# Reordered prelude in front of an unchanged loop: linear attention, slot routing and an MLP on one core

**Profile.** How to read it: one execution, slowest core, us unless ns; L and a number is a source line. 1 busy time by engine, 2 the same in 40 slices (tenths; PEclk the granted TensorE clock), 3 DMA queues, 4 the chain that set the end, 5 groups by cost and what they waited for, 6 DMA issues and landing times.

```text
span 380.9 us, 13067 instructions
## 1 busy us (share of the span) xinstructions
PE 363.7 (95%) x5260; PEld 326.1 (86%) x5260; DVE 244.1 (64%) x445; ACT 204.3 (54%) x389; POOL 59.0 (15%) x81
## 2 busy tenths in 40 slices
PE   1698999999999999999999999999999999999996
PEld 1587888888886345899999999999999999999996
DVE  7656777777775813788765556665755666666662
ACT  3645566665552114877655556555555655565552
POOL 6635446454400400000000000000000000000000
PEclk9999999999999999999999999999999999999999
DMA  5927999999967999000020002000200020002002
GB/s 118 266 66 230 302 342 331 327 343 344 379 280 284 379 423 377 29 2 1 2 83 0 3 2 83 0 0 0 83 0 0 0 83 0 0 0 83 2 0 83
DMA packets 21781, 50.72 MB, mean 133 GB/s; under 512 B 3776, under 2 KB 14784, under 8 KB 21376
## 3 DMA queue, kind: packets, MB, share of 16 engines
q1 hardware_dynamic: 20928, 50.34, 38.6%
q10 hardware_dynamic: 832, 0.10, 0.2%
HBM read 45.71 MB, written 4.72 MB: 132 GB/s over the span
## 4 chain that ended last, share of the span: by engine, by line
PE 95%; DVE 2%; issue 2%; ACT 1%; DVEq 0%; ACTq 0%
PE out_ps L1268 51%; PE score_ps L993 6%; PE h_ps L1250 6%; PE y_ps L1025 4%; PE y_ps L1020 3%; PE turn_ps L984 3%; PE inc_ps L1003 3%; PE wide L1179 3%; PE wide L1204 3%; PE x_ps L1011 3%; PE inc_ps L1050 2%; PE out_ps L1287 2%; PE inc_ps L1056 1%; PE wide L1231 1%; PE wide L1191 1%
## 5 line engine op out<-in xcount | busy, mean ns | idle before, releaser
L1268 PE MATMUL out_ps<-w_lo,act_hi 128*128 128x384 f32 x372 | 125.0, 336 | 0.0
L1268 PE MATMUL out_ps<-w_hi,act_hi 128*128 128x384 f32 x372 | 124.6, 335 | 0.0
L1268 PE MATMUL out_ps<-w_hi,act_lo 128*128 128x384 f32 x372 | 124.3, 334 | 0.0
L952 DVE TENSOR_TENSOR act<-relu_h 128x512 f32<-128x512 f32 x96 | 66.4, 692 | 71.9 <-ACT relu_h L700 71.9
L700 ACT ACTIVATE relu_h<-h_ps 128x512 f32<-128x512 f32 x96 | 57.5, 599 | 87.2 <-PE h_ps L1250 87.2
L1268 PEld LDWEIGHTS out_ps<-w_lo,act_hi 128*128 128x128 f32 x372 | 69.8, 188 | 3.8
L1268 PEld LDWEIGHTS out_ps<-w_hi,act_lo 128*128 128x128 f32 x372 | 69.9, 188 | 0.0
L1268 PEld LDWEIGHTS out_ps<-w_hi,act_hi 128*128 128x128 f32 x372 | 69.8, 188 | 0.0
L957 DVE TENSOR_TENSOR act_lo<-act,act_hi 128x512 fp32r<-128x512 f32 x96 | 66.5, 692 | 4.6 <-ACT act_hi L703 1.0
L703 ACT ACTIVATE act_hi<-relu_h 128x512 fp32r<-128x512 f32 x96 | 60.9, 634 | 3.8
L1250 PE MATMUL h_ps<-mix_t,gin 128*128 (+1 forms) x96 | 37.2, 391 | 0.1
(11 more groups left out here) (180 smaller groups left out, 432.6 us busy)
## 6 DMA issues: line engine op xcount, KB each, us to landing
w_sb<-in_w SPq DMA_DIRECT2D x16, 768.0 KB, 6.7
w_room<-in_w SPq DMA_DIRECT2D x8, 768.0 KB, 8.8
rows_t<-in_rk_t SPq DMA_DIRECT2D x48, 96.0 KB, 4.8
vals<-in_rkv_n SPq DMA_DIRECT2D x24, 192.0 KB, 4.5
keys_in<-in_rkv_n SPq DMA_DIRECT2D x22, 192.0 KB, 5.2
out_dram<-y_sb SPq DMA_DIRECT2D x5, 768.0 KB, 3.6
w_early<-in_w SPq DMA_DIRECT2D x4, 768.0 KB, 9.3
w_w<-in_w SPq DMA_DIRECT2D x4, 768.0 KB, 7.2
```

The costliest lines, as they stand in the source:

```text
L952: nc.vector.tensor_tensor(act[f % 2][:, :], relu_h[f % 2][:, :], relu_h[f % 2][:, :], ALU.mult).then_inc(act_done, 1)
L1268: last = nc.tensor.matmul(out_ps[t][:, 0:DM], a[f % 4][:, tok], w[:, f], start=(f == 0 and i == 0), stop=(f == NF - 1 and i == 2))
```

**Starting point.**

| what | value |
|---|---|
| time, median of 3 runs | 383.66 us (382.96 to 383.74) |
| the profiled execution: its time, its span | 382.64 us, 380.9 us |
| TensorE matmul busy (PE) | 363.7 us, 95% of the span |
| TensorE weight load busy (PEld) | 326.1 us |
| VectorE (DVE), ScalarE (ACT), GpSimd (POOL) busy | 244.1, 204.3, 59.0 us |
| chain that ended last, by engine | PE 95%, DVE 2%, issue 2%, ACT 1% |

**Task.**

```python
for t in range(S):                                    # _attn_ref
    kt, vt, rt = (k[:, :, t], v[:, :, t], r[:, :, t])
    cur = np.einsum('bhd,bhe->bhde', u[None] * kt, vt)
    y[:, :, t] = np.einsum('bhd,bhde->bhe', rt, state + cur)
    state = w[None, :, :, None] * state + np.einsum('bhd,bhe->bhde', kt, vt)
...
logits = x @ phi                                      # _moe_ref, x = y by tokens
d = logits - logits.max(0, keepdims=True)
d = np.exp(d)
d /= d.sum(0, keepdims=True) + 1e-09
slot_input = d.T @ x
...
for e in range(E):
    h = np.maximum(slot_input[e] @ w1[e], 0.0)
    slot_out[e] = h @ w2[e]
...
c = logits - logits.max(1, keepdims=True)
c = np.exp(c)
c /= c.sum(1, keepdims=True) + 1e-09
return (c @ slot_out).astype(np.float32)
...
h = x @ w_in                                          # _moe2_ref
r = np.maximum(h, 0.0)
return ((r * r) @ w_out).astype(np.float32)
```

**Modification.** The loads of the first keys come ahead of the first queries; `u` is loaded by ScalarE's queue and `phi` by SyncE's. Some loads of the first two chunks wait for TensorE's progress (`score_mm`, `y_mm`). ScalarE's clears of `x_t` and `scores` come ahead of the powers, and it clears `x_sb`; GpSimd clears `phi_sb` and `state_a`, and `rows_t` later. The score, output and increment banks are written by identity matmuls on TensorE. The first scores are computed ahead of the second first-key transposes, and three memsets of VectorE go behind the first masks. The loop's bodies are not changed.

```diff
@@ SyncE
-            for half, rows in enumerate(HEAD_ROWS):
-                sp.dma_start(u_sb[rows, :], ...).then_inc(u_in, 16)
...
-            for hp in range(2):
-                load_rows(0, hp)
-                load_keys_first(hp)
-            for hp in range(HP):
-                load_rows(*later(0, hp, 2))
-                load_keys(*later(0, hp, 2))
-                load_vals(0, hp)
+            sp.wait_ge(keys_cleared, 1)
+            load_keys_first(0)
+            load_rows(0, 0)
+            load_vals(0, 0)
+            load_keys_first(1)
+            load_rows(0, 1)
+            load_keys(0, 2)
+            load_rows(0, 2)
+            load_vals(0, 1)
+            load_keys(0, 3)
+            sp.wait_ge(phi_cleared, 1)
+            for odd in range(2):
+                for half, rows in enumerate(HEAD_ROWS):
+                    sp.dma_start(phi_sb[odd][rows], ...).then_inc(phi_in, 16)
+            sp.wait_ge(score_mm, 2)
+            load_rows(0, 3)
+            load_vals(0, 2)
+            sp.wait_ge(y_mm, 1)
+            load_keys(1, 0)
+            load_rows(1, 0)
+            load_vals(0, 3)
+            load_keys(1, 1)
+            load_rows(1, 1)
@@ GpSimd
-            nc.gpsimd.memset(rows_t[32:64, 2:HP], 0.0).then_inc(rows_cleared_late, 1)
-            pool.wait_ge(rows_cleared_late, 1)
             chained(nc.gpsimd.memset(ident[:, :], 0.0))
...
+            for odd in range(2):
+                last = nc.gpsimd.memset(phi_sb[odd][:, :, :], 0.0)
+            last.then_inc(phi_cleared, 1)
...
+            nc.gpsimd.memset(rows_t[32:64, 2:HP], 0.0).then_inc(rows_cleared_late, 1)
+            pool.wait_ge(rows_cleared_late, 1)
+            nc.gpsimd.memset(state_a[:, :, :, :], 0.0).then_inc(x_cleared, 1)
@@ ScalarE
-            sc.wait_ge(cleared, 2)
-            for odd in range(2):
-                for half, rows in enumerate(HEAD_ROWS):
-                    sc.dma_start(phi_sb[odd][rows], ...).then_inc(phi_in, 16)
+            for half, rows in enumerate(HEAD_ROWS):
+                sc.dma_start(u_sb[rows, :], ...).then_inc(u_in, 16)
...
+            clear(x_t[:, :, :, :].rearrange("p a b t -> p (a b t)"), HP * B * P).then_inc(x_cleared, 1)
+            for i in range(2):
+                clear(scores[i][:, :, :, :].rearrange("p h b t -> p (h b t)"), BANK).then_inc(room_cleared, 1)
+            clear(x_sb[:, :, 0:DM], B * DM).then_inc(x_cleared, 1)
             sc.wait_ge(powers_mm, 1)
             nc.scalar.activation(powers_n[:, :, :]..., ACT.Copy).then_inc(powers_n_done, 1)
-            clear(y_ps[:, :], 2 * BANK).then_inc(ps_cleared, 1)
-            clear(inc_ps[:, :], 2 * BANK).then_inc(ps_cleared, 1)
-            for i in range(2):
-                clear(scores[i]..., BANK).then_inc(room_cleared, 1)
+            second_queries(0, 0)
             copy_first_keys(0)
-            second_queries(0, 0)
             second_queries(0, 1)
             copy_first_keys(1)
-            clear(x_t..., HP * B * P).then_inc(x_cleared, 1)
@@ VectorE
-            nc.vector.memset(rows_t[32:64, 0:2], 0.0)
-            nc.vector.memset(keys_first[32:64, :], 0.0).then_inc(rows_cleared, 1)
-            for odd in range(2):
-                last = nc.vector.memset(phi_sb[odd][:, :, :], 0.0)
-            last.then_inc(cleared, 1)
+            nc.vector.memset(keys_first[32:64, :], 0.0).then_inc(keys_cleared, 1)
+            nc.vector.memset(rows_t[32:64, 0:2], 0.0).then_inc(rows_cleared, 1)
...
+                if i == LOGS - 1:
+                    ve.wait_ge(u_in, 2 * 16)
+                    nc.vector.tensor_tensor(uw..., u_sb..., w_sb..., ALU.mult).then_inc(uw_done, 1)
...
-            nc.vector.memset(state_a[:, :, :, :], 0.0).then_inc(x_cleared, 1)
-            nc.vector.memset(x_sb[:, :, 0:DM], 0.0)
-            nc.vector.memset(x_sb[:, :, DM:XC], 1.0)
             for tile in (lg_sb, p_sb, disp):
                 nc.vector.memset(tile[:, :], 0.0)
-            nc.vector.memset(ones[:, :], 1.0)
-            nc.vector.memset(acc[:, :], 0.0)
-            nc.vector.memset(OLD_PEAK, FAR).then_inc(x_cleared, 1)
+            nc.vector.memset(x_sb[:, :, DM:XC], 1.0).then_inc(x_cleared, 1)
...
             mask_scores(0, 0)
+            nc.vector.memset(ones[:, :], 1.0)
+            nc.vector.memset(acc[:, :], 0.0)
+            nc.vector.memset(OLD_PEAK, FAR).then_inc(ones_done, 1)
@@ TensorE
+            pe.wait_ge(const_step, IDENT)
+            for pair in (y_ps, inc_ps):
+                for j in range(2):
+                    turn_identity(pair[:, BANK * j:BANK * j + B * SUB], B * SUB // P)
+            turn_identity(score_ps[:, 0:BANK], BANK // P)
...
-            for hp in range(2):
-                pe.wait_ge(k_first, hp + 1)
-                if hp:
-                    pe.wait_ge(kt_done, LEAD - 2 + hp)
-                turn_first_keys(hp)
+            pe.wait_ge(k_first, 1)
+            turn_first_keys(0)
             pe.wait_ge(q2_done, 1)
             unit_scores(0)
-            pe.wait_ge(ps_cleared, 2)
+            pe.wait_ge(k_first, 2)
+            pe.wait_ge(kt_done, LEAD - 2 + 1)
+            turn_first_keys(1)
             pe.wait_ge(const_step, SWAP)
             pe.wait_ge(phi_in, 4 * 16)
-            pe.wait_ge(x_cleared, 3)
+            pe.wait_ge(x_cleared, 4)
             with pe.Fori(LEAD, LEAD + UNITS, HP) as w:
```

More of the change, by code:

```diff
@@ L227, in program @@
         rows_cleared = sem("rows_cleared")
+        keys_cleared = sem("keys_cleared")
+        phi_cleared = sem("phi_cleared")
+        ones_done = sem("ones_done")
         rows_cleared_late = sem("rows_cleared_late")
-        ps_cleared = sem("ps_cleared")
         const_step = sem("const_step")
@@ L330, in _ @@
                 sp.dma_start(w_sb[rows, :], w_t[half]).then_inc(decay_in, 16)
-            for half, rows in enumerate(HEAD_ROWS):
-                sp.dma_start(u_sb[rows, :], u.rearrange("(a h d) -> h d a", h=2, d=D)[half],
-                             allow_slow_non_contiguous=True).then_inc(u_in, 16)
             def load_rows(c, hp):
@@ L367, in load_w2 @@
                 sp.dma_start(w2_of(e)[:, part], w2[e].rearrange("(p k) d -> p k d", p=P)[:, part]).then_inc(w2_in[e], 16)
-            for hp in range(2):
-                load_rows(0, hp)
-                load_keys_first(hp)
-            for hp in range(HP):
-                load_rows(*later(0, hp, 2))
-                load_keys(*later(0, hp, 2))
-                load_vals(0, hp)
+            sp.wait_ge(keys_cleared, 1)
[11 more added lines that the diff above has]
+                for half, rows in enumerate(HEAD_ROWS):
+                    sp.dma_start(phi_sb[odd][rows], phi.rearrange("(a h d) s -> h d a s", h=2, d=D)[half ^ odd]
+                                 ).then_inc(phi_in, 16)
+            sp.wait_ge(score_mm, 2)
[7 more added lines that the diff above has]
+            load_rows(1, 1)
             for hp in range(HP):
@@ L514, in _ @@
             nc.scalar.activation(small[:, 4:8], small[:, 0:4], ACT.Exp)
-            sc.wait_ge(cleared, 2)
-            for odd in range(2):
-                for half, rows in enumerate(HEAD_ROWS):
-                    sc.dma_start(phi_sb[odd][rows], phi.rearrange("(a h d) s -> h d a s", h=2, d=D)[half ^ odd]
-                                 ).then_inc(phi_in, 16)
+            for half, rows in enumerate(HEAD_ROWS):
+                sc.dma_start(u_sb[rows, :], u.rearrange("(a h d) -> h d a", h=2, d=D)[half],
+                             allow_slow_non_contiguous=True).then_inc(u_in, 16)
             def copy_ya(n, hp):
@@ L615, in clear @@
             def clear(into, words):
-                return nc.scalar.activation(into, ident[:, 0:1].broadcast_to([P, words]), ACT.Copy, scale=0.0)
+                source = ident[:, 0:1].broadcast_to([P, words])
+                if len(into.shape) == 3:
+                    source = source.rearrange("p (b d) -> p b d", b=into.shape[1])
+                return nc.scalar.activation(into, source, ACT.Copy, scale=0.0)
+            clear(x_t[:, :, :, :].rearrange("p a b t -> p (a b t)"), HP * B * P).then_inc(x_cleared, 1)
+            for i in range(2):
+                clear(scores[i][:, :, :, :].rearrange("p h b t -> p (h b t)"), BANK).then_inc(room_cleared, 1)
+            clear(x_sb[:, :, 0:DM], B * DM).then_inc(x_cleared, 1)
             sc.wait_ge(powers_mm, 1)
@@ L621, in _ @@
                                  ACT.Copy).then_inc(powers_n_done, 1)
-            clear(y_ps[:, :], 2 * BANK).then_inc(ps_cleared, 1)
-            clear(inc_ps[:, :], 2 * BANK).then_inc(ps_cleared, 1)
-            for i in range(2):
-                clear(scores[i][:, :, :, :].rearrange("p h b t -> p (h b t)"), BANK).then_inc(room_cleared, 1)
+            second_queries(0, 0)
             copy_first_keys(0)
-            second_queries(0, 0)
             second_queries(0, 1)
             copy_first_keys(1)
-            clear(x_t[:, :, :, :].rearrange("p a b t -> p (a b t)"), HP * B * P).then_inc(x_cleared, 1)
```

(7 more changed lines are left out.)

**Forecast.** TensorE was taken as the chain behind its loop's start, with ScalarE's clears holding that start back before and phi's loads after. 2.0 us (start) + 1.7 us (higher rate) = 3.7 us gained: 380.0 us, 8 times in 10 between 377.4 and 383.4.

**Outcome.** The edit saved 0.95% of the run time.

| what | before | after |
|---|---|---|
| median | 383.66 us (5 runs, 382.96 to 383.77) | 379.57 us (5 runs, 378.59 to 380.98) |
| the profiled execution: time, span | 382.64, 380.9 us | 380.79, 379.1 us |
| first instruction of TensorE's loop | 15.88 us | 13.50 us |
| start of the loop's second, fifth and last unit | 23.13, 35.93, 113.09 us | 19.61, 32.47, 111.25 us |

The ratio is 0.9905 with a 95% interval of 0.9884 to 0.9926: faster by about 1%, which is 3.6 us of 383.66. So the traces cannot account for the whole of the 4.09 us.

What follows compares the result with a forecast made beforehand.

Steps and rivals of the forecast that it cites:

- The start: Ahead of TensorE's loop: scores start near 9 us, phi's landing and the loop's start at 13.5 to 14, about 2 us gained.
- The higher rate: Loop's first unit: identity matmuls may bring TensorE's higher rate earlier; worth up to 2.5 us, counted as 1.7 us.
- the upper end that the forecast named: Loop's first unit at TensorE's higher rate: worth up to 2.5 us, of which 1.7 us was counted.
- The five pieces: TensorE's five pieces of 5 us up to 21 us, which would halve at the higher rate.
- The sum: Whole kernel: 2.0 us from the earlier start plus 1.7 us from the higher rate, 3.7 us gained.
- An earlier start reaches the end almost whole: From loop start to kernel end: TensorE is the chain, so about 2 us of earlier start should arrive almost whole.
- The other side: phi lands at 16 us or later, held-back loads stall units 2 to 4 by a microsecond or so; about 385 us.

**Why the prediction was right.**

The main cause of the measured gain (383.66 to 379.57 us, 4.09 us by the medians) is that TensorE's loop starts 2.38 us earlier, 13.50 instead of 15.88 us: it no longer waits for the end of ScalarE's clears (15.31 us) but for the loads of phi (about 13.0 us). That phi sets the start is shown by moving phi alone to the front, which brought the start to 12.19 us, and by a run with the bank fill cut to short matmuls, in whose trace the loads of phi end the wait at 13.16 us. That an earlier start pays by itself is shown best by the run without the pacing of the first loads: its start was 2.68 us earlier than before, its first unit 7.10 us long, hardly shorter than the 7.25 of before, and 2.77 us of lead arrived at the last unit.

- **The start.** Forecast were first scores near 9 us, a gate by phi, and phi's landing and the start together at 13.5 to 14 us. Measured were 9.26 us, that gate, a landing by about 13.0 us, and 13.50 us: the early end of the range, 2.38 us of gain for the 2.0 in the sum.
- **The higher rate.** The identity matmuls were to be worth 1.7 us, as TensorE would run the loop's first unit at its higher rate. The first unit did become 1.14 us shorter (7.25 to 6.11 us), but it is not shown that these matmuls did it. With them it took 7.03 to 7.17 us in three other kernels (without pacing, with phi in front, and with the fill put alone into the kernel before); without the long ones it took 7.22 us in one and 6.36 us in another. They did speed up the first scores, 1.10 us against 1.96 before, but these are over before phi lands. What the rate would be worth was sized well: with the gap in front of the loop filled by more matmuls the granted clock stayed at 1.00 and the unit took 4.70 us, 2.5 us less than before, the upper end that the forecast named. (The five pieces that it halves take 5.83 us up to 21.80 us in the trace, not 5.) What it had too small is the loss to the wait for phi, in which TensorE idles for 2.60 us. And even with the gap filled the kernel took 380.96 us, not less, so at the end of the kernel no gain by the rate is shown.
- **The sum.** 3.7 us were forecast and 4.09 us measured by the medians. In the traces the loop leads the kernel before by 3.52 us at its second unit (2.38 by the start and 1.14 by the first unit) and 3.46 us at its fifth. That the total came so near is in part luck: the start gave more and the first unit less than forecast, the first unit varies from kernel to kernel as said, a loss that was not foreseen follows, and for the rest of the 4.09 us there is no trace.
- **An earlier start reaches the end almost whole.** This step holds only in part. In the profiled execution 1.63 us were lost again after 81 us: GpSimd's keys came late (18.1 us of waits, 3.2 before), so its products met two small steps of VectorE, which took 0.76 and 1.19 us instead of 0.16, and TensorE waited 1.51 us behind them. Such pairs stand in the four traces with 18 us and more of waits for keys, and in none of the four with under 5 us. Without the pacing of the first loads the waits fell to 2.0 us, no step was stretched, and the lead of 2.76 us at the fifth unit was kept to the last. The median did not fall by that (379.75 us). Whether the pairs are also what spreads the runs is not shown: the other runs have no trace.
- **The other side.** phi landing at 16 us or later did not happen. Loads held back do cost, though not as stalls of units 2 to 4 as feared, but much later and through VectorE.

What stays open: TensorE stopped for 0.3 to 2 us in the middle of groups of matmuls, where the profile shows no wait, one to three times in its first pass through the loop, in all eight kernels (0.85 us before, 1.09 us after). The stops move with the kernel and can eat a gain: with the output and increment banks cleared by ScalarE again the loop started at 14.10 us, 1.78 us earlier than before, but the kernel took 383.0 us; its trace has stops of 1.95 and 0.58 us, and 0.68 us of lead at the fifth unit. The fill alone in the kernel before gained 1.1 us by the medians (383.52 to 382.4), with a start 1.07 us earlier, but in its trace three stops of 2.21 us in all had eaten that by the fifth unit. Their cause was not tried, and differences of a microsecond between these kernels prove little.

**What to carry to other kernels.**

In front of a loop, list all that its first instruction waits for, with the time when each ends; a reordering gains down to the second latest and no further, and the new last one here was a small load put at the back of a queue. An engine that has to idle there can lose its rate just before the work that matters: the matmuls at the beginning were spent on a wait, and only those up to the gate kept the first unit fast (4.70 us), though here the kernel as a whole got no faster by them (380.96 us). And where the loop behind is full (after the change the DMA engines are at a share of about 1.0 from 36 us on), part of the time gained is owed to the loads: look for it in the waits of the next engines, not only on TensorE.

**What was not expected of the hardware.**

- A VectorE step on one column per partition, 0.16 us, took 1.19 us beside a GpSimd product with two inputs and ended 0.02 us after it.
- The same 32 score matmuls took 0.89 to 1.10 us at a granted clock of 1.00, and 1.98 and 1.99 us at 0.50 (with phi moved to the front, and with the fill alone in the kernel before). In the trace of before the column reads 1.00 all through, though these matmuls took 1.98 us at 16.85 us; so it does with the fill cut short, where they took 1.99 us at 9.44 us. There the durations tell the rate and the column does not.
- In the run without pacing the granted clock was already 0.52 in the stretch from 12 to 13 us, TensorE being idle since 10.89 us; in the changed kernel, idle since 10.90 us, it was still 1.00 there, after the same matmuls in both. With phi moved to the front the clock fell earlier still, to 0.50 by 11 us, after a gap of 0.31 us; with the fill alone it fell while the first scores were running (0.61 in the stretch from 12 to 13 us). One gap in front of the loop does not tell when the rate falls.
